# Moving the softmax multiplication of the first eight pairs from VectorE to POOL

**Profiler page.** The page is one execution under the profiler, slowest core; times in us unless marked ns, Lnnn a source line. Parts: engine busy times, 40 slices in busy tenths (PEclk is TensorE's granted clock), DMA queues, the critical chain, the costliest instruction groups (busy, mean ns, idle before and its releaser), DMA issues.

```text
span 622.4 us, 8943 instructions
## 1 busy us (share of the span) xinstructions
PE 603.9 (97%) x3282; PEld 477.0 (77%) x3282; DVE 472.5 (76%) x840; ACT 319.3 (51%) x628; POOL 252.2 (41%) x234
## 2 busy tenths in 40 slices
PE   8798999999999999999999999999999999999996
PEld 5576777777777778888877777777888888888884
DVE  5737898876776765678888788788888887777775
ACT  4747555666656662433433645444654444644442
POOL 5754787773221212247677313332222222122221
PEclk9987999999999999999999999999999999999999
DMA  8995222111121100123323100000100000100001
GB/s 305 321 376 189 64 81 75 37 38 50 33 68 37 38 17 1 34 86 101 103 70 114 35 1 0 1 1 2 40 29 1 0 1 1 68 0 2 0 1 68
DMA packets 29035, 38.72 MB, mean 62 GB/s; under 512 B 10816, under 2 KB 15424, under 8 KB 28992
## 3 DMA queue, kind: packets, MB, share of 16 engines
q1 hardware_dynamic: 28992, 38.15, 19.3%
HBM read 34.21 MB, written 3.15 MB: 60 GB/s over the span
## 4 chain that ended last, share of the span: by engine, by line
PE 50%; DVE 19%; issue 17%; ACT 8%; POOL 5%; POOLq 0%; ACTq 0%; DVEq 0%
PE ps L690 20%; PE ps L647 8%; PE ps L649 7%; PE ps L648 7%; POOL g_lo L481 4%; DVE arg L957 3%; DVE arg L959 3%; PE ps L624 3%; ACT arg L855 2%; DVE g_raw L1020 2%; PE ps L588 2%; DVE arg L953 2%; DVE turns L950 2%; PE ps L606 2%; DVE g_raw L1021 1%
## 5 line engine op out<-in xcount | busy, mean ns | idle before, releaser
L647 PE MATMUL ps<-x_hi,win_hi 128*128 128x512 f32 x384 | 155.3, 404 | 0.0
L649 PE MATMUL ps<-x_hi,win_lo 128*128 128x512 f32 x384 | 151.3, 394 | 0.0
L648 PE MATMUL ps<-x_lo,win_hi 128*128 128x512 f32 x384 | 150.9, 393 | 0.0
L481 POOL TENSOR_TENSOR g_lo<-g_raw,g_hi 128x512 fp32r<-128x512 f32 x47 | 61.2, 1303 | 196.1 <-ACT g_hi L809 188.0
L477 POOL TENSOR_TENSOR g_lo<-arg,g_hi 128x512 fp32r<-128x512 f32 x48 | 71.2, 1483 | 103.5 <-ACT g_hi L806 103.5
L855 ACT ACTIVATE arg<-arg,bias_halfpi 128x512 f32<-128x512 f32 x48 | 34.7, 724 | 121.6 <-DVE arg L959 121.4
L647 PEld LDWEIGHTS ps<-x_hi,win_hi 128*128 128x128 f32 x384 | 72.7, 189 | 18.7 <-issue 2.5
L649 PEld LDWEIGHTS ps<-x_hi,win_lo 128*128 128x128 f32 x384 | 72.6, 189 | 16.5
L648 PEld LDWEIGHTS ps<-x_lo,win_hi 128*128 128x128 f32 x384 | 72.9, 190 | 15.2
L690 PE MATMUL ps<-wout_hi,g_hi 128*128 128x512 f32 x188 | 74.9, 398 | 4.7 <-POOL g_lo L481 4.6
L1013 DVE SCALAR_TENSOR_TENSOR tmp_b<-tmp_b 128x512 f32<-128x512 f32 x48 | 49.4, 1028 | 38.0 <-ACT tmp_b L873 38.0
(11 more groups left out here) (92 smaller groups left out, 994.4 us busy)
## 6 DMA issues: line engine op xcount, KB each, us to landing
win_raw<-w_in_dram SPq DMA_DIRECT2D x32, 256.0 KB, 3.3
wout_raw<-w_out_dram SPq DMA_DIRECT2D x32, 256.0 KB, 4.1
k_t<-k_dram SPq DMA_DIRECT2D x8, 400.0 KB, 9.1
v_rows<-v_dram SPq DMA_DIRECT2D x4, 768.0 KB, 8.7
keys_ring<-kw_dram SPq DMA_DIRECT2D x16, 192.0 KB, 2.9
v_ring<-vw_dram SPq DMA_DIRECT2D x16, 192.0 KB
out_dram<-result SPq DMA_DIRECT2D x12, 256.0 KB, 4.1
q_ring<-q_dram SPq DMA_DIRECT2D x16, 128.0 KB, 2.6
```

Of the source, the lines that this page charges most:

```text
L481: nc.gpsimd.tensor_tensor(g2_lo[n % 3][:], g_raw[n % 2][:], g2_hi[n % 3][:].bitcast(F32), ALU.subtract).then_inc(g_lo_done, 1)
L647: nc.tensor.matmul(dst, win_hi[c][:, k, :], x_hi[t][k][:], start=(k == 0), stop=False)
L648: nc.tensor.matmul(dst, win_hi[c][:, k, :], x_lo[t][k][:], start=False, stop=False)
L649: last = nc.tensor.matmul(dst, win_lo[c][:, k, :], x_hi[t][k][:], start=False, stop=(k == KD - 1))
```

**Starting point.**

| what | before |
|---|---|
| time, median of 3 runs | 623.55 us (622.75 to 623.68) |
| the profiled execution: time / span | 624.43 us / 622.4 us |
| TensorE matmul busy | 603.9 us, 97% of the span |
| VectorE busy | 472.5 us, 76% |
| ScalarE busy | 319.3 us, 51% |
| POOL busy | 252.2 us, 41% |
| mean granted TensorE clock | 0.989 |

**Reference program.**

```python
k_sum = k.reshape(B, H, nb, block, D).max(axis=3)        # B, H, S, D = 2, 8, 768, 64
v_sum = v.reshape(B, H, nb, block, D).mean(axis=3)       # block, window = 32, 16
scores_l = scale * np.matmul(q, k.transpose(0, 1, 3, 2)) # kept where |i - j| < window
scores_s = scale * np.einsum('bhsd,bhnd->bhsn', q, k_sum) + np.log(block)
a = softmax(np.concatenate([masked scores_l, scores_s], axis=-1))
x = np.matmul(a, np.concatenate([v, v_sum], axis=2))     # to 1536 x 512
h = x @ w_in;   x = (h * np.cos(h)) @ w_out              # 512 x 2048 x 512
h = x @ w_in2;  out = (h * np.tanh(softplus(h))) @ w_out2
```

**Change tried.** The sums and reciprocals stay on VectorE for every pair. For pairs 0 to 7 the multiplication is taken out of `normalise` and done on POOL by `normalise_early(j)`, which stands behind the key tile of pair j+4 for j from 0 to 5, and behind all key tiles for pairs 6 and 7, ahead of the splitting of the weights. `spread_vsum` gets one more wait, on multiplications that stand ahead of it.

```diff
+            def normalise_early(j):
+
+                pool.wait_ge(inverted, j + 1)
+                nc.gpsimd.tensor_tensor(probs_tile(j)[:], probs_tile(j)[:],
+                                        rtotal[:, j % 3, :].unsqueeze(2).broadcast_to([P, NB, KC]), ALU.mult).then_inc(normed, 1)
+
             def spread_vsum(p, behind):
 
                 pool.wait_ge(keys_ready, behind)
+                pool.wait_ge(normed, behind - 4)
                 pool.wait_ge(vsum_sb, 1)
@@
                 if j < FIRST:
                     gather_keys(j)
                 add_maxima(j)
+                if j >= 4:
+                    normalise_early(j - 4)
                 if j in (5, 6, 7, 8):
                     spread_vsum(j - 5, j + 1)
+            normalise_early(6)
+            normalise_early(7)
             split_in(0)
@@
                 nc.vector.reciprocal(rtotal[:, slot, :], rtotal[:, slot, :]).then_inc(inverted, 1)
+                if j < FIRST:
+                    return
                 dve.wait_ge(inverted, j + 1)
                 nc.vector.tensor_tensor(probs_tile(j)[:], probs_tile(j)[:],
```

**Outcome.** The kernel now needs 0.92% more time.

The changed kernel took 629.15 us (median of 4 runs, 627.21 to 631.58) against 623.15 us before (median of 4 runs in the same comparison): ratio 1.0092, 95% interval 1.0063 to 1.0121. It is 6.0 us slower, inside the range that was forecast (628.5 to 636.5), 2.9 us under the 632.0 us that was forecast. The profiled execution took 628.84 us with a span of 627.1 us, 4.7 us longer than the span of before, whose profiled execution (624.43 us) was itself 1.3 us above its kernel's median.

The account below looks back on a forecast made before the run. The start was taken as bound by a chain across engines. 7.7 us late, plus 2 to 4 us of low clock, less 1.4 us and an unstated part of the clock's, was kept as 8.5 us: 632.0 us, range 628.5 to 636.5.

Parts of the forecast that it names:

- place: In POOL's program at the start, multiplications stand behind later key tiles and the spreading; predicted to matter more than speed.
- The speed of the engine: Each of eight multiplications takes about 1.2 us on POOL against 0.66 us on VectorE; predicted as the smaller matter.
- The first step: Pair 0's multiplication follows key tile 4 on POOL and ends near 13.4 us instead of 10.12, 3.3 us late.
- The loop: Late column sums delay POOL's spreading, key tile 6 and pair 2's multiplication, which ends at 25.7 us: 7.7 us late.
- a low clock under the column sums: TensorE's new idle stretches exceed 2.37 us, so the sums of the values run at a low clock: 2 to 4 us added.
- the return: VectorE gives back about 1.4 us before the first x_lo, and a later full clock part of 2 to 4 us.
- The share from VectorE: VectorE gives about 1.4 us back before the first x_lo, for which TensorE had idled 2.37 us.
- The way to no loss: The start's own gaps and low-clock stretch from 29.57 us close and absorb the whole delay, ending near 623.5 us.

**Why the prediction was right, and what it sized wrongly.**

- **Main cause: place, as forecast.** The change puts the multiplication of pair j behind the key tile of pair j+4 in POOL's program. POOL reaches key tile 6 only behind a spreading (`spread_vsum`) that needs TensorE's column sums of the values, and TensorE runs those sums behind the transpositions that need the multiplications. With POOL multiplying all eight pairs at earlier places in its program the kernel took 622.8 us, ratio 0.9987 (0.9974 to 1.0000) to the kernel before; with VectorE multiplying and only the wait for the key tile added it took 631.56 us, 1.0114 (1.0090 to 1.0138). The changed kernel took 629.15 us, 1.0092 (1.0063 to 1.0121).
- **The speed of the engine was not the cause.** The prediction estimated 1.2 us for a multiplication on POOL; it took 0.99, against 0.66 on VectorE where POOL was quiet, 1.5 times as long. The Trainium skill, GPSIMD Engine Reference, section Engine selection, gives POOL as about 2 times slower than VectorE for elementwise work with two inputs; the 1.5 measured here is less. All eight took 7.9 us on POOL, against 6.8 us on VectorE, where four of them began while POOL was at work and took 0.86 to 1.41 us. That difference does not show in the time once the places are right: at earlier places the first product began 3.1 us sooner than before the change.
- **The first step was sized well.** The prediction had pair 0's multiplication end near 13.4 us, 3.3 us late; it ended at 13.13, and the transposition began at 13.27 instead of 10.27.
- **The loop was sized nearly right, a little long.** The transposition of pair 2 was forecast 7.7 us late, and 2 to 4 us were added for a low clock under the column sums, with no working shown: 9.7 to 11.7. It was 9.1 us late. TensorE had waited 3.54 us for the first transposition, and the batch of sums behind that wait took 4.87 us instead of 2.76, 2.1 us more, with the granted clock at 0.66 in the window from 10 to 20 us. The prediction argued from length: TensorE's new idle stretches would exceed the old one of 2.37 us, behind which the products with the values ran at the low clock. That fits the first wait and not the second: 3.45 us ahead of the transposition of pair 2, which then took 0.66 us, with the granted clock at 1.00 from 20 to 30 us. Running the sums ahead of the transposition closed that wait to 0.55 us, brought the batch to 2.73 us and the kernel to 625.26 us: about two thirds of the loss (3.9 of 6.0 us) went through the column sums.
- **The step that was mis-sized is the return.** The prediction counted 1.4 us back from VectorE and an unstated part of the clock's 2 to 4 us, and kept 8.5 us; 6.0 us were measured, and 4.7 between the two profiled executions. The share from VectorE was right: TensorE's wait for the first x_lo (the low part of the attention output, which VectorE writes and the values of pair 2 wait for) fell from 2.37 to 0.90 us. The clock gave back more than was counted; the sum of the prediction leaves at most 1.8 us for it (7.7 and 4 late, 1.4 back, 8.5 kept). Of the 9.1 us at pair 2's transposition, 8.2 were left when the values of pair 2 were multiplied (37.74 against 29.57). From there to the first product (with `w_in`) TensorE took 3.78 us instead of 5.93, at full clock where the kernel before had 1.2 GHz (granted 0.50 in 30 to 36 us, after the change 1.00), and 6.0 us were left. By the second product (with `w_out`) 4.2 us were left; the window from 45 to 60 us had 0.89 instead of 0.77. So the kernel before already paid for a low clock in its start; the late start paid for it earlier, under the column sums, and was spared part of the later one. With 6.0 us the time lies 0.65 us above the lower end of the range: the mechanism is borne out better than the size.
- **The way to no loss that the prediction named, the start's own gaps absorbing the whole delay, did half of it.** Those gaps and low-clock stretches gave back about half of 9.1 us. From the second product on the delay stayed, as the prediction had it: 4.2 us there, 4.7 at the end.
- **Relieving VectorE brought little even at good places.** With the multiplications at earlier places, the start ran ahead, by 3.1 us at the first product, until TensorE waited 3.20 us for the queries of pair 10; those scores began at 51.12 us, against 51.28 in the kernel before. That load takes back what the start gained, although it was issued 2.8 us sooner; whether bringing it in sooner would turn the lead into time was not tried.

**What to carry to other kernels.**

When work moves to another engine, its place in that engine's program can matter more than its length, as it did here: ask what stands ahead of it there, what that waits for, and whether the wait leads back through a third engine's order to the moved work's own consumer. A loop of program orders need not deadlock to cost; it shows in a trace as two engines idle in turn, each waiting for the other (here 9.00 us on POOL, 3.54 and 3.45 us on TensorE). Adding the new wait alone to the old kernel, with no work moved, shows whether order alone makes a loss; its size can differ (here 8.2 us against 6.0), since the clock and the other engines change with it.

**What the runs showed of the hardware.**

- POOL's multiplication took 0.99 us in each of the eight places of the changed kernel. VectorE's took 0.66 us for each of pairs 0 to 3 and 1.41 us for pair 6, which began while POOL's subtraction for the weights was running; that subtraction (27.30 to 28.57 us) took its usual 1.27 us meanwhile. VectorE's row from the kernel before:

```profile
27.67 1.41 DVE L929 TENSOR_TENSOR probs<-probs,rtotal 128x480 f32<-128x480 f32 x1
```

  The Trainium skill, GPSIMD Engine Reference, section Key points, says that POOL shares its SBUF interfaces with VectorE and contends with VectorE instructions that read two SBUF inputs. The trace agrees, and in these rows it is VectorE that lost time. It is not always VectorE: in the kernel before, VectorE's multiplication of pair 3 began 0.03 us ahead of POOL's copy of the keys for key tile 6, kept its 0.66 us, and the copy took 0.99 us; in the changed kernel, with that multiplication gone from VectorE, the same copy took 0.51 us. In both cases the one that began later was the one that took longer. So the change also freed POOL's own work.

```profile
19.29 0.66 DVE L929 TENSOR_TENSOR probs<-probs,rtotal 128x480 f32<-128x480 f32 x1
```

```profile
19.32 0.99 POOL L432 TENSOR_SCALAR keys_early<-k_t 128x384 f32<-128x384 f32 x1
```

```profile
24.92 0.51 POOL L432 TENSOR_SCALAR keys_early<-k_t 128x384 f32<-128x384 f32 x1
```

- In the changed kernel a longer time went with a lower clock: its four runs took 627.21, 628.84, 629.46 and 631.58 us at mean granted clocks of 0.992, 0.991, 0.989 and 0.984. The mean does not settle the time by itself: with the column sums ahead of the transposition one run took 625.99 us at 0.995 and another 625.15 us at 0.991. A single profile of such a kernel can lie 2 us off its median.
